# Linear attention, then two Strassen-multiplied expert layers: attention's loads gated at its head alone, the first expert weights loaded and split later

**Profile.** One profiled execution on the slowest core, in us unless ns is written; L12 is line 12 of the kernel. 1 busy time (PEld: TensorE's weight loads), 2 busy tenths in 40 slices (PEclk: granted clock), 3 DMA queues, 4 the chain that ended last, 5 costly groups with the idle time before them and its releaser, 6 DMA issues.

```text
span 1061.9 us, 15184 instructions
## 1 busy us (share of the span) xinstructions
PE 1048.9 (99%) x5742; PEld 871.2 (82%) x5742; DVE 884.2 (83%) x935; ACT 608.9 (57%) x879; POOL 331.0 (31%) x244
## 2 busy tenths in 40 slices
PE   8899999999999999999999999999999999999999
PEld 6787888888888888888888888888888888888887
DVE  5797989878879878789899988978886986978696
ACT  3775675557664666665664645556445555544453
POOL 1864550004540015530035554005444102544000
PEclk9999999999999999999999999999999999999999
DMA  9999668654438644365643335632225751140456
GB/s 367 414 386 388 254 228 266 219 199 139 178 119 275 212 139 169 139 246 197 217 154 100 119 119 219 213 124 80 61 63 149 265 197 60 46 116 21 139 189 188
DMA packets 82904, 195.75 MB, mean 184 GB/s; under 512 B 30600, under 2 KB 39432, under 8 KB 75408
## 3 DMA queue, kind: packets, MB, share of 16 engines
q1 hardware_dynamic: 77104, 189.74, 51.5%
q10 hardware_dynamic: 5728, 5.05, 1.4%
HBM read 152.18 MB, written 42.48 MB: 183 GB/s over the span
## 4 chain that ended last, share of the span: by engine, by line
PE 92%; DMA 5%; POOL 1%; ACT 1%; DVE 0%; SPq 0%; issue 0%; ACTq 0%; DVEq 0%; POOLq 0%
PE Y L956 13%; PE Y L958 13%; PE Y L957 13%; PE Z L958 9%; PE Z L957 9%; PE X L958 9%; PE X L957 9%; PE Z L956 9%; PE X L956 9%; DMA qv_sb<-qkv 3%; DMA item_scratch<-ops 1%; DMA kk_sb<-qkv 1%; PE Z L906 1%; PE X L877 1%; POOL kk_sb L838 1%; PE Y L877 0%
## 5 line engine op out<-in xcount | busy, mean ns | idle before, releaser
L796 POOL TENSOR_TENSOR w_ops<-raw_w,w_ops 128x512 fp32r<-128x512 f32 x90 | 128.4, 1426 | 494.0 <-ACT w_ops L1083 493.9
L1151 ACT CAST ops<-hid 128x1024 fp32r<-128x1024 f32 x147 | 154.6, 1054 | 155.3 <-PE Y L958 53.3
L1563 DVE TENSOR_TENSOR ops<-hid,ops 128x1024 fp32r<-128x1024 f32 x147 | 179.7, 1226 | 37.7 <-ACT ops L1151 37.4
L796 POOL TENSOR_TENSOR w_ops<-sums_w,w_ops 128x512 fp32r<-128x512 f32 x120 | 166.6, 1391 | 122.2 <-ACT w_ops L1083 121.8
L956 PE MATMUL Y<-ops,w_ops 128*128 128x512 f32 x360 | 140.2, 389 | 1.1 <-DVE hid L1763 1.1
L957 PE MATMUL Y<-ops,w_ops 128*128 128x512 f32 x360 | 140.1, 389 | 0.0
L958 PE MATMUL Y<-ops,w_ops 128*128 128x512 f32 x360 | 140.1, 389 | 0.0
L1176 ACT ACTIVATE gt<-gt 128x512 f32<-128x512 f32 x72 | 45.1, 632 | 111.9 <-DVE gt L1783 39.0
L956 PE MATMUL Y<-ops 128*128 128x512 f32 (+1 forms) x264 | 100.3, 380 | 0.0
L957 PE MATMUL Y<-ops 128*128 128x512 f32 (+1 forms) x264 | 100.1, 379 | 0.0
L958 PE MATMUL Y<-ops 128*128 128x512 f32 (+1 forms) x264 | 100.1, 379 | 0.0
(11 more groups left out here) (183 smaller groups left out, 2247.1 us busy)
## 6 DMA issues: line engine op xcount, KB each, us to landing
ops<-item_scratch SPq DMA_DIRECT2D x147, 512.0 KB, 3.5
raw_w<-w_f SPq DMA_DIRECT2D x30, 1024.0 KB, 5.1
item_scratch<-hid SPq DMA_DIRECT2D x30, 512.0 KB, 3.1
qv_sb<-qkv SPq DMA_DIRECT2D x11, 1024.0 KB, 9.1
kk_sb<-qkv SPq DMA_DIRECT2D x9, 1024.0 KB, 9.5
y_scratch<-hid SPq DMA_DIRECT2D x12, 512.0 KB, 5.9
raw<-y_scratch SPq DMA_DIRECT2D x3, 2048.0 KB, 9.3
raw<-w_b SPq DMA_DIRECT2D x5, 1024.0 KB, 5.1
```

The costliest lines, as they stand in the source:

```text
L796: nc.gpsimd.tensor_tensor(w_ops[:, k, 1], front_w_source(m, k), f32(w_ops[:, k, 0]), ALU.subtract).then_inc(w_lo, 1)
L1151: nc.scalar.copy(hop_at(bk, n)[:, 0], hid[:, 2 * g:2 * g + 2, OPERAND[k], :])\
L1563: nc.vector.tensor_tensor(hop[:, 1], hid[:, 2 * g:2 * g + 2, OPERAND[k], :], f32(hop[:, 0]), ALU.subtract).then_inc(own_lo if bk.own_place ...
```

**Starting point.**

| what | value |
|---|---|
| time before, median of 3 runs | 1064.07 us (1063.6 to 1064.29) |
| profiled execution, its own time / its span | 1063.59 us / 1061.9 us |
| busy: PE / DVE / ACT / POOL | 99% / 83% / 57% / 31% of the span |
| granted TensorE clock | 0.998 |
| bytes moved by DMA in 0 to 180 us | 59.48 MB |
| weights: first load issued (L522) | 20.61 us |
| early quad 1, second half: issued (L528) / first used by GpSimd (L822) | 48.59 us / 60.78 us |
| last q/v load: issued (L516) / SyncE released by it (L540) | 69.66 us / 78.06 us |
| last early item finished by GpSimd (L838) | 83.34 us |

**Computes.**

```python
# q, k, v: (4, 8, 768, 64) float32
for t in range(S):                                   # decaying linear attention
    state = gamma * state + einsum('bhd,bhe->bhde', k[:, :, t], v[:, :, t])
    y[:, :, t] = scale * einsum('bhd,bhde->bhe', q[:, :, t], state)
x = y.transpose(0, 2, 1, 3).reshape(3072, 512)
h = maximum(x @ w_in, 0);  x = (h * h) @ w_out       # w_in 512x2048
x_n = x / sqrt(mean(x * x) + 1e-6) * rms_g
out = (silu(x_n @ w_gate) * (x_n @ w_val)) @ w_out2  # w_gate, w_val 512x1536
```

**Modification.**

`GATED = 4`. Ahead of the loop, `load_kk(4)` waits for k of pair 2 rather than of pair 0, and `load_qv(4)` for q/v of pair 2 rather than k of pair 2. In the loop the waits on earlier loads exist only for n = 0 and 2, two loads back; from n = 4 on a load waits only for its ring place. The weights of the first product load at n = 4 (before: n = 0), early quad 0 at 6 and 8 (2 and 4), the gains at 10 (6), early quad 1 at 12 and 14 (8 and 10). ScalarE's `high_w(0, k)` go from chunks 4 to 7 to chunks 7 to 10, and the quads' steps from chunks 10 to 23 to chunks 13 to 23. What is computed and how many bytes are moved stay the same.

```diff
 KRING, QRING = 3, 3
+GATED = 4
...
         def early_at(x):
-            return 10 + x * 14 // 22
+            return 13 + x * 11 // 22
...
             load_kk(2)
             load_qv(2)
-            sp.wait_ge(*kk_ready(0))
+            sp.wait_ge(*kk_ready(2))
             load_kk(4)
-            sp.wait_ge(*kk_ready(2))
+            sp.wait_ge(*qv_ready(2))
             load_qv(4)
             for n in range(0, NCH - 2 * KRING, 2):
                 sp.wait_ge(scores_done, n + 2)
                 if chunk_at(n)[1] < CH - 1:
                     sp.wait_ge(*key_scaled(n + 1))
-                sp.wait_ge(*qv_ready(n + 2))
+                if n < GATED:
+                    sp.wait_ge(*kk_ready(n + 4))
                 load_kk(n + 2 * KRING)
                 sp.wait_ge(chunk_done, n + 2)
                 if n == 0:
                     sp.wait_ge(state_done, updates_by(1))
-                sp.wait_ge(*kk_ready(n + 4))
+                if n < GATED:
+                    sp.wait_ge(*qv_ready(n + 4))
                 load_qv(n + 2 * QRING)
-                if n == 0:
-                    sp.wait_ge(*qv_ready(4))
+                if n == 4:
                     load_raw_w(0)
-                if n in (2, 4):
-                    load_early_quad(0, (n - 2) // 2)
-                if n == 6:
+                if n in (6, 8):
+                    load_early_quad(0, (n - 6) // 2)
+                if n == 10:
                     sp.dma_start(gains[:], rms_g).then_inc(consts_loaded, 16)
-                if n in (8, 10):
+                if n in (12, 14):
                     sp.wait_ge(w_lo, 7)
                     sp.wait_ge(quad_sum, 1)
                     sp.wait_ge(quad_hi, 1)
-                    load_early_quad(1, (n - 8) // 2)
+                    load_early_quad(1, (n - 12) // 2)
...
-                if 4 <= n < 8:
-                    high_w(0, 2 * n - 8)
-                if 4 <= n < 7:
-                    high_w(0, 2 * n - 7)
+                if 7 <= n < 11:
+                    high_w(0, 2 * n - 14)
+                if 7 <= n < 10:
+                    high_w(0, 2 * n - 13)
```

**Predicted.** It took attention, the first 84 us, as bound by nearly full DMA and TensorE. Head -2, waited back +2, bubbles and later weights -1 to +1 summed to about 0: 1063.7 us, range 1060.3 to 1067.3.

**Outcome.** Run time went up by 0.62%.

| | before | after |
|---|---|---|
| time, median | 1063.97 us (1063.6 to 1064.29) | 1070.04 us (1069.86 to 1070.72) |
| ratio | 1 | 1.0062, 95% interval 1.005 to 1.0074 |
| span of the profiled execution | 1061.9 us | 1068.4 us |
| first expert run starts | 84.43 us | 89.71 us |
| its seventh product starts | 102.56 us | 108.79 us |

The kernel is 6.1 us slower, outside the stated range. The whole of it is there when the seventh product of the first expert run starts: 108.79 - 102.56 = 6.2 us. Behind that TensorE is as full as before: the spans differ by 6.5 us.

A forecast was written before the change was run, and what follows sets the result against it.

The forecast's parts named there:

- head -2: Start of attention: TensorE's 2.19 us wait for pair 2's q/v load shrinks, giving back up to about 2 us.
- waited back +2: Last q/v landing and first expert run: if stores start no earlier, the 2 us lead becomes 2 us more waiting.
- bubbles and later weights -1 to +1: Attention: DMA short of work before chunk 8, plus weights loaded later; together -1 to +1 us.
- At the head up to 2 us come back: Start of attention: pair 2's q/v load shares the engines with one load fewer, so up to about 2 us return.
- Ungated loads can leave the DMA short of work for about 1 us: Before chunk 8: a DMA gap of about 1 us would push the last q/v landing back by as much.
- All that was loaded ahead of the last q/v load still is: End of attention: same loads, weights included, precede the last q/v load, so its landing at 78.06 us hardly moves.
- The strongest way to the slower side: Late attention: quad 1's second half holds key scaling, GpSimd ends near 87 us; costs 3 us, 1067 us; slower given 0.28.
- If the stores of the early items start no earlier: Seventh product of the first expert run: items' stores release it, so a 2 us lead becomes 2 us more waiting.

**Why the prediction was wrong.**

The main cause of the measured 6.1 us is in two halves that add up. The new waits at the head cost 2.8 us: alone they gave 1066.75 us against 1063.96. The later weights cost 3.3 us: with the old waits kept they gave 1067.03 us against 1063.76.

The step that failed is the prediction's sum: "head -2, waited back +2, bubbles and later weights -1 to +1: about 0". Its last term, put at no more than 1 us, measured 2.8 us for the bubbles and 3.3 us for the later weights. Either alone lies inside the stated range; their sum doesn't. A "pair" below is two chunks of attention; "quad 1" is the second set of back weights that is prepared during attention.

- **At the head up to 2 us come back, since the q/v load of pair 2 shares the DMA with one load fewer.** Wrong. That load was issued at 4.2 us and had landed at about 14.7 us in both kernels, 10.55 and 10.34 us later; TensorE's wait for it ended at 14.90 and 14.74 us. A load issued behind it at 9.8 us had not slowed it by more than 0.2 us. A lead did arise later, 3.7 us when pair 10 began (39.09 us instead of 42.78), from half-rate matmuls and small stops that the changed kernel lacked in this execution. That it came is luck, and it was lost again.
- **Ungated loads can leave the DMA short of work for about 1 us.** That the DMA would move less was right, the place and the size were wrong; this was the first mis-sized term. It is the head, where only two loads are in flight, that moves less, not the ungated part: with the head's waits alone the kernel lost as much as with all of them. The changed kernel moved 1.4 MB less in the first 40 us, 3.3 us of a full DMA, and 0.96 MB, 2.3 us, with the head's waits alone. Nothing later made this up: at 75 us they were still 1.4 and 0.90 MB behind. That this shortfall is the whole of the 2.8 us is argued from the sizes. The last q/v load released SyncE at 80.20 us instead of 78.06 in the changed kernel but already at 79.23 us with the head's waits alone. In neither did TensorE wait for it; with the head's waits alone the time was lost at q/v loads before it. Nor were idle gaps all of it: with the head's waits alone the DMA share in the second 20 us was 1.00 instead of 1.02, while the bytes fell by 7%. The Trainium skill, "DMA: Bandwidth & Descriptors", in the section "Anatomy of one DMA — SWDGE (gpsimd) path", says that a transfer's fixed cost is mostly the time until its completion is signalled. That could leave a gap where a load waits for a landing and too little else is in flight; but these loads are issued by SyncE and no trace here splits a load into its parts.
- **All that was loaded ahead of the last q/v load still is, so its landing hardly moves, and the sum is 0.** The first half is right; it overlooked that fewer bytes at the head push the same bytes back. It also took the DMA as the only bound. From 40 to 60 us the DMA was as full as before (415 and 414 GB/s) and TensorE was busy 13.26 us of 20 instead of 17.83.
- **The strongest way to the slower side: quad 1's second half holds ScalarE's casts and so the key scaling, GpSimd ends near 87 us, 3 us.** This happened, and its price alone was close (3.3 us). ScalarE stood 5.04 us for that load, 4.14 us for the first quad's and 6.06 us for the first product's weights, and TensorE waited 6.4 us for scaled keys in all, 2.0 us of it behind quad 1. GpSimd ended at 94.5 us, since the load took 13.75 us from a later issue and GpSimd's thirteen steps from then on 17.9 us. The failure was to keep it as a rival with a chance, when its margin could be read from the program order: load at iteration 14, first split at chunk 17, where before it was iteration 10 and chunk 15. The Trainium skill, "TensorE: Matmul & The Clock Gate", in "Architectural detail: the array is 16× 32×32, not 1× 128×128", states that ScalarE's queue is strictly first in, first out. The trace agrees: no scaling of keys ran during the 4.14 and 5.04 us.
- **If the stores of the early items start no earlier, a lead becomes waiting in the first expert run.** In the other direction this step held: of 4.4 us of lateness at the start of the expert run (old waits, late weights) 2.75 us were left at its seventh product, and of 2.6 us (head's waits alone) 1.7 us. But with late weights another chain takes leads away: quad 1's, through GpSimd's sums, ScalarE's last split and four held stores. With quad 1's splits put behind the scaling (old waits, late weights) the expert run started 1.8 us sooner and its seventh product still started at 108.74 us. With all splits moved in the changed kernel the waits for keys fell from 6.4 to 0.8 us and the time stayed at 1070.2 us, the product at 108.71 us.

So the late weights act in two ways that end at nearly the same time: ScalarE's standstill delays attention (expert run at 88.86 us instead of 84.43), and the late end of quad 1 holds ScalarE's first copies of the expert run. With the old waits the second was 0.2 us short of binding. In the changed kernel it binds: quad 1 landed at 76.4 us instead of 74.2, and ScalarE was free at 94.7 us instead of 91.7. Removing the first alone gains nothing, which is shown: 1067.87 us against 1067.03, and 1070.19 against 1070.04. That removing the second alone gains nothing was not tried. Nor was it settled whether the loads or the steps of the late weights cost more, as each holds the other.

**What to carry to other kernels.**

Where the DMA is full up to the last load that matters, bytes not moved at the start are not made up: here 0.96 MB less in the first 40 us went with a loss of 2.8 us, though TensorE was not behind until 54 us. So an early lead of the busiest engine says little where the DMA is full: compare the bytes moved as well. Deferring a prefetch is not free when its consumer sits in an in-order queue ahead of critical work: compare, iteration by iteration, where the load is issued with where its first reader stands, and count its time to landing under a full DMA (here 12 to 17 us for quad 1's last 0.5 MB). And before removing one wait, look whether a second chain ends at the same time. Here ScalarE's key scaling and its first copy of the expert run both hung on one late load, 0.2 us apart. (That the seventh product started within 0.1 us in three different kernels is in part chance: those three executions took 1069.8 to 1070.2 us, and for one of the kernels that is 2.1 us above its median.)

**What the hardware did that was not expected.**

In the kernel with the old waits, the late weights and quad 1's splits behind the scaling, the granted clock of 60 to 80 us was 0.91, and pair 20's sixteen score matmuls after a wait of 1.94 us took 1.98 us, where most groups of sixteen took 1.16 us:

```profile
60.00:80.00 20.00, 18.06 (x372) 16.70 (x370) 15.74 (x28) 15.14 (x50) 10.84 (x9) 0.91 0.93 376
```

```profile
73.27 1.98 PE L878 MATMUL X<-qv_sb,kk_sb 64*128 64x128 f32 x16 [1.94 <-DMA qv_sb<-qkv]
```

This is the lower of the two levels, 1.2 instead of 2.4 GHz, for part of the stretch. It is not tied to that kernel. With all the new waits alone a wait of 2.11 us was followed by half rate (clock of 60 to 80 us 0.91); with the head's waits alone one of 2.07 us at the same place was not (1.00):

```profile
61.82 2.00 PE L880 MATMUL X<-qv_sb,kk_sb 64*128 64x128 f32 x16 [2.11 <-DMA qv_sb<-qkv]
```

```profile
61.75 1.16 PE L878 MATMUL X<-qv_sb,kk_sb 64*128 64x128 f32 x16 [2.07 <-DMA qv_sb<-qkv]
```

The same pair stands at the head: behind 2.19 us of idle time the kernel before ran at half rate (2.08 us), behind 2.16 us the changed kernel did not (1.16 us). So an idle time of about 2 us is sometimes followed by a slow stretch and sometimes not. It may be why the kernels with more such waits scatter more (1064.98 to 1068.63 us with the head's waits alone, 1062.72 to 1064.73 us for the kernel before); that link is argued, not shown.
